# First layer of two expert mixtures: activations stationary, split rounded weights moving, the result turned by TensorE

## The chip, the cores and the metric

One core of one Trainium2 chip. The metric is the device time of one execution in microseconds, and the median of several runs is compared.

## The reference

Causal block attention, then a mixture of experts with a capacity, then a second mixture for the tokens that a skip score lets through. All is float32.

```python
# attention: q, k, v (4, 8, 576, 64) -> x (2304, 512)
# mixture 1: N, D, E, F = 2304, 512, 8, 1024; capacity N // E * 2
logits = x @ w_gate
expert_idx = np.argmax(logits, axis=1)        # one expert per token
h = np.maximum(np.einsum('ecd,edf->ecf', disp, w1), 0.0)
y = np.einsum('ecf,efd->ecd', h, w2)
out[i] = gate_w[i] * y[expert_idx[i], pos[i]]
# mixture 2, on the rows with x @ w_skip > 0
h = np.maximum(xc[mask] @ w1[e], 0.0)
y[mask] = gate_w[mask, None] * (h @ w2[e])
out[do_compute] = xc + y
```

## The kernel before

Attention puts its rows, routed to experts, into a queue in memory; each mixture (phase 0 and phase 1) then takes the rows of the queue in tiles of 128, expert after expert, and the number of tiles of an expert is read from a table while the kernel runs. The first layer of a tile (`hidden`) is float32: 128x128 pieces of w1 are stationary, the transposed rows xT move, and the hidden values come out transposed, as the second layer needs them. The second layer (`values_of`) is three rounded products: w2 and the hidden values are each split into a high and a low part, 128x128 pieces of the hidden values stationary and 512 columns of w2 moving. ScalarE rounds (`split_w2`, `relu`), VectorE subtracts to get the low part, and at the first tile of an expert the 2 MB of its w2 are split in four quarters while TensorE is in the first layer. In phase 0 each tile also routes the rows of the tile before it for the second mixture (`transpose_y`, `chunk_logits`, `add_logits`, `ranks_y`, with some twenty small VectorE operations). Weights lie in four raw slots in SBUF and are reloaded by SyncE behind the experts that are done. The first two tiles of each phase stand outside the loops.

Of the kernel before, what the change touches and what calls it, by code (L numbers as in the profile page):

```python
# [5 lines left out]
def attention_moe_moe_kernel(nc, q, k, v, w_gate, w1, w2, capacity, w_skip, w_gate2, w1b, w2b, out):  # L6
# [9 lines left out]
    f32r = mybir.dt.float32r  # L16
# [46 lines left out]
    assert B == WSLOT and NPAIR == DC == FC // 2  # L63
# [38 lines left out]
    with ctx:  # L102
# [7 lines left out]
        w1s = [sb(f"w1_{i}", [P, DC, F]) for i in range(WSLOT - 1)]  # L110
# [54 lines left out]
        tables = sb("tables", [P, 3 * 192])  # L165

        tabf, *tabs = [tables[:, n * 192:(n + 1) * 192] for n in range(3)]
# [8 lines left out]
        attention.enter_context(nc.sbuf_tensor("w2_first", [P, WSLOT - 2, FC, D], fp32))  # L176
# [21 lines left out]

        w2all = sb("w2all", [P, WSLOT, FC, D])
        w1s.append(sb("w1_last", [P, DC, F]))  # L200
        w2s = [w2all[:, i, :, :] for i in range(WSLOT)]
# [18 lines left out]
        lg2p = ps[:, 5, 0:E + 1].rearrange("p (g e) -> p g e", g=1)  # L220
        lgTp = ps[:, 7, 0:P]
        rk2p = ps[:, 6, 0:2 * E].rearrange("p (g e) -> p g e", e=E)
# [9 lines left out]
        w1_loaded = [sem(f"w1_loaded{i}") for i in range(WSLOT)]  # L232
        w2_loaded = [sem(f"w2_loaded{i}") for i in range(WSLOT)]
# [22 lines left out]
        class Phase:  # L256

            def __init__(self, n):
# [5 lines left out]
                self.weights_here, self.w2_hi_ready, self.w2_split = [  # L264
                    sem(f"{what}_{n}") for what in ("weights_here", "w2_hi_ready", "w2_split")]
# [20 lines left out]
        T_N, T_CUM, T_PAD, T_ROW, T_SLOT, T_FIRST = range(6)  # L286
# [12 lines left out]
        def load_w(eng, phase, e, slot, nth):  # L299

            a, c = ((w1, w2), (w1b, w2b))[phase]
            eng.dma_start(w1s[slot][:, :, :], a[e, :, :].rearrange("p (c f) -> p c f", f=F)
                          ).then_inc(w1_loaded[slot], 16)

            eng.dma_start(w2s[slot][:, :, :], c[e, :, :].rearrange("p (c d) -> p c d", d=D)
                          ).then_inc(w2_loaded[slot], 16)


# [9 lines left out]
        def _(sp):  # L318
# [9 lines left out]
            def load_quarter_w1(e, u):  # L328
                sp.dma_start(w1s[e][:, u, :], w1[e, :, u * F:(u + 1) * F]).then_inc(w1_loaded[e], 16)

            def load_quarter_w2(e, u):
                sp.dma_start(w2s[e][:, 2 * u:2 * u + 2, :],
                             w2[e, :, 2 * u * D:(2 * u + 2) * D].rearrange("p (c d) -> p c d", d=D)
                             ).then_inc(w2_loaded[e], 16)
# [25 lines left out]
            for pair in range(PAIRS):  # L360
# [11 lines left out]
                if b < WSLOT - 1:  # L372
                    load_quarter_w1(b, u)
                if b < WSLOT - 2:
                    load_quarter_w2(b, u)
# [11 lines left out]
            def reload(slot, nth):  # L387

                sp.wait_ge(w1_loaded[slot], FIRSTLOAD + LOAD * (nth - 1))
                sp.wait_ge(w2_loaded[slot], FIRSTLOAD + LOAD * (nth - 1))  # L390

            before = [(w2_loaded[slot], FIRSTLOAD) for slot in range(WSLOT)]

            def replace(phase, e):

                slot = e % WSLOT
                done = sp.value_load(tab(phase, T_CUM, e + 1), min_val=0, max_val=NT)
                if e < WSLOT:  # L400
                    tiles = sp.value_load(tab(phase, T_N, e + WSLOT), min_val=0, max_val=NT)
                reload(slot, 2 * phase + e // WSLOT + 1)
                for last in before:
                    sp.wait_ge(*last)
                before[:] = [(w2_loaded[slot], FIRSTLOAD + LOAD * (2 * phase + e // WSLOT + 1))]
                sp.wait_ge(ph[phase].tile_done, done + 1)
                if e < WSLOT:

                    sp.sem_inc(carried, 1)

                    with sp.If(tiles > 0):
                        load_w(sp, phase, e + WSLOT, slot, 2 * phase + 2)
                    with sp.Else():
                        sp.sem_inc(w1_loaded[slot], 16)
                        sp.sem_inc(w2_loaded[slot], 16)
                else:
                    load_w(sp, 1, slot, slot, 3)

            for phase in range(2):
# [7 lines left out]
                if phase == 0:  # L427

                    sp.wait_ge(p.loaded, 16 * (RING - 1))
                    for u in range(NPAIR):  # L430
                        load_quarter_w2(WSLOT - 2, u)
                    for u in range(NPAIR):
                        load_quarter_w1(WSLOT - 1, u)
                        load_quarter_w2(WSLOT - 1, u)
# [4 lines left out]
                for e in range(E - 1 if phase == 0 else WSLOT):  # L439
                    replace(phase, e)  # L440
            for phase in range(2):
                sp.wait_ge(ph[phase].padded, 16 * E)
            for slot in range(WSLOT):
                reload(slot, 4)
# [3 lines left out]
        def _(pool):  # L448
# [147 lines left out]
            for phase in range(2):  # L596
# [40 lines left out]

                pool.sem_inc(p.y_copied, 1)
# [21 lines left out]
                total = pool.value_load(tab(phase, T_CUM, E), min_val=FIRSTS, max_val=NT)  # L660
                if phase:
                    scatter_out(0)
# [11 lines left out]
                with pool.If(total > FIRSTS):  # L674
                    with pool.Fori(FIRSTS, total) as t:
# [3 lines left out]
                        load_rows(row_of(t + RING), ds(t % RING, 1))  # L679
                        if phase == 0:  # L680
                            scatter_values(t)
                        else:
                            scatter_out(t)
# [103 lines left out]
        def _(dve):  # L787
# [156 lines left out]
            def split_first(eighth):  # L944
                dve.wait_ge(first_hi_ready, eighth + 1)
                ins = vec.tensor_tensor(w2_lo[:, eighth, :].bitcast(f32r), w2s[0][:, eighth, :], w2_hi[:, eighth, :], ALU.subtract)
                if eighth % 2:
                    ins.then_inc(ph[0].w2_split, 1)
# [61 lines left out]
            n_, cum_, pad_, row_, over, tmp = [tabf[:, r, :] for r in range(6)]  # L1010
# [9 lines left out]
            def make_table(phase):  # L1020
# [8 lines left out]
                for k_, to, of in ((1, over[:, E:], tmp), (2, tmp[:, E:], over), (4, cum_, tmp)):  # L1029
# [3 lines left out]
                vec.tensor_scalar(tabs[phase][:, T_CUM, 1:E + 1], cum_[:, 1:E + 1], float(FIRSTS), None, ALU.add)  # L1033
                link(vec.scalar_tensor_tensor(out=tmp[:, 0:E], in0=n_[:, 0:E], scalar=-float(P), in1=onward[:, :],
# [12 lines left out]
                link(vec.tensor_copy(tabs[phase][:, T_SLOT, :], over))  # L1047
                link(vec.tensor_tensor(tabs[phase][:, T_FIRST, 1:32], over[:, 1:32], over[:, 0:31], ALU.not_equal))
                link(vec.scalar_tensor_tensor(out=tabs[phase][:, T_FIRST, :], in0=over, scalar=float(E),
                                              in1=tabs[phase][:, T_FIRST, :], op0=ALU.is_lt, op1=ALU.mult))  # L1050
                if phase == 0:
                    link(vec.tensor_scalar(over, tile_no[:, 0, :], 1.0, cum_[:, E:E + 1], ALU.add, ALU.is_equal))
                    vec.tensor_scalar(hold[:, :], over, 16.0 * FIRSTS, 16.0, ALU.mult, ALU.add)
                    vec.tensor_scalar(tabs[0][:, T_PAD, BUT_ONE:BUT_ONE + 1], cum_[:, E:E + 1], float(FIRSTS - 1), None, ALU.add)

                link(vec.scalar_tensor_tensor(out=tabs[phase][:, T_N, E:2 * E], in0=tabs[phase][:, T_CUM, 0:E], scalar=32.0,
                                              in1=tabs[phase][:, T_N, 0:E], op0=ALU.mult, op1=ALU.add))
                signal(p.table_ready, 1)(vec.tensor_scalar(tabs[phase][:, T_SLOT, :], tabs[phase][:, T_SLOT, :],
                                                           WSLOT - 1, None, ALU.bitwise_and))
# [18 lines left out]
            for phase in range(2):  # L1078
# [6 lines left out]
                def split_w2(slot, before, quarters=range(4), of=p):  # L1085

                    for n in quarters:
# [3 lines left out]
                                          w2_hi[:, chunks, :].unsqueeze(1), ALU.subtract).then_inc(of.w2_split, 1)  # L1091
# [7 lines left out]
                def route_begin(value):  # L1099
# [33 lines left out]
                def look_ahead(t):  # L1133
                    dve.sem_inc(carried, 1)
                    return (dve.value_load(tabs[phase][0:1, T_SLOT, ds(t + 1, 1)], min_val=0, max_val=WSLOT - 1),
                            dve.value_load(tabs[phase][0:1, T_FIRST, ds(t + 1, 1)], min_val=0, max_val=1))

                def split_next(t, slot, first_tile):
                    with dve.If(first_tile > 0):
                        split_w2(ds(slot, 1), t * 4 + 4)  # L1140
                    with dve.Else():

                        dve.sem_inc(p.w2_split, 4)

                def tile(t):
                    ahead = look_ahead(t)
# [16 lines left out]
                    split_next(t, *ahead)  # L1163
# [22 lines left out]
                dve.sem_inc(p.w2_split, 4)  # L1186
# [22 lines left out]
        def _(act):  # L1209
# [46 lines left out]
            def split_first(eighth):  # L1256
                if eighth == 0:
                    act.wait_ge(w2_loaded[0], FIRSTLOAD)
                sc.activation(w2_hi[:, eighth, :].bitcast(f32r), w2s[0][:, eighth, :], ACT.Copy).then_inc(first_hi_ready, 1)
# [31 lines left out]

# [424 lines left out]
```

## Time and profile before

| | |
|---|---|
| median of 3 runs | 662.22 us (661.84 to 663.06) |
| the profiled execution | 663.4 us, span 661.8 us |
| PE busy | 642.2 us, 97% of the span |
| PEld busy | 561.3 us, 85% |
| DVE busy | 370.6 us, 56% |
| ACT busy | 268.5 us, 41% |
| POOL busy | 214.9 us, 32% |
| L1567 (first layer) PE | 159.5 us x1344, and 86.3 us x704 |
| L1575 (second layer) PE | 104.6, 100.3 and 99.9 us, x256 each |
| chain that ended last | PE 82%, DVE 7%, DMA 4%, issue 3% |

PE is TensorE's matmuls, PEld its weight loads, which overlap them; DVE is VectorE, ACT ScalarE, POOL GpSimd. Matmuls are pipelined, so a busy time in a row is longer than the distance between two starts.

### The profile page before, as it was taken

To read this page: it belongs to the slowest core of one execution; us is meant where nothing else is said; L and a number is where in the kernel's file an instruction comes from. 1 tells how busy PE (TensorE), PEld (TensorE's weight loads), DVE (VectorE), ACT (ScalarE), POOL (GpSimd) and SP (SyncE) were. 2 spreads that over 40 slices of the span, in tenths; PEclk is the share of its full clock that TensorE was granted. 3 is DMA by queue.
4 is the path that set the end of the run, shared out by engine and by line. 5 is a ranking of instruction groups with operands and counts; after the bars stand their busy time and mean duration, and the time that the engine had idled before them with its cause. 6 is when DMAs were issued, how large, how long until landed. Compare 5 with 4: busy or idle time off the path is not lost.

```text
span 661.8 us, 16469 instructions
## 1 busy us (share of the span) xinstructions
PE 642.2 (97%) x5360; PEld 561.3 (85%) x5361; DVE 370.6 (56%) x1033; ACT 268.5 (41%) x657; POOL 214.9 (32%) x336
## 2 busy tenths in 40 slices
PE   7999999999999999999999999999999999999997
PEld 6788777777778888999888889987889998999996
DVE  4887998997887533377444366335611561411144
ACT  4676666666652122255221144224121542321142
POOL 6654457457340322232222223221212321121112
PEclk7999999999999999999999999999999999999999
DMA  7845747536321658113511078850482789411101
GB/s 245 216 160 169 263 152 225 185 122 198 113 75 52 173 182 311 33 39 105 222 32 32 32 285 323 348 222 35 149 326 66 301 327 370 160 48 48 32 18 35
DMA packets 30621, 106.38 MB, mean 161 GB/s; under 512 B 7214, under 2 KB 7726, under 8 KB 28017
## 3 DMA queue, kind: packets, MB, share of 16 engines
q1 hardware_dynamic: 20512, 81.55, 34.8%
q0 software_dynamic: 8912, 22.36, 10.2%
q10 hardware_dynamic: 1152, 1.87, 0.9%
q8 instruction: 28, 0.46, 0.3%
q14 instruction: 17, 0.13, 0.1%
HBM read 83.96 MB, written 28.63 MB: 170 GB/s over the span
## 4 chain that ended last, share of the span: by engine, by line
PE 82%; DVE 7%; DMA 4%; issue 3%; POOL 2%; ACT 1%; ACTq 0%; POOLq 0%; DVEq 0%
PE ps L1567 32%; PE ps L1575 25%; PE ps L1472 6%; PE ps L1416 5%; PE ps L1447 4%; PE ps L1479 3%; DVE negmax L827 2%; DMA rows<-queue 2%; PE ps L1539 2%; PE ps L1407 2%; PE ps L1545 1%; PE ps L1440 1%; PE ps L1553 1%; DMA queue<-pad 1%; ACT probs L1242 1%
## 5 line engine op out<-in xcount | busy, mean ns | idle before, releaser
L1567 PE MATMUL ps<-xT,w 128*128 128x128 f32 x1344 | 159.5, 276 | 1.2 <-issue 1.0
L1567 PEld LDWEIGHTS ps<-xT,w 128*128 128x128 f32 x1344 | 155.2, 192 | 5.0 <-issue 3.0
L1575 PE MATMUL ps<-w_hi,hT_hi 128*128 128x512 f32 x256 | 104.6, 409 | 1.2 <-DVE hT_lo L1096 1.2
L1575 PE MATMUL ps<-w_lo,hT_hi 128*128 128x512 f32 x256 | 100.3, 392 | 0.0
L1575 PE MATMUL ps<-w_hi,hT_lo 128*128 128x512 f32 x256 | 99.9, 390 | 0.0
L1242 ACT ACTIVATE probs<-ps,negmax 128x128 f32<-128x128 f32 (+3 forms) x128 | 66.1, 525 | 50.6 <-DVE negmax L827 50.5
L1567 PE MATMUL ps<-xT,w_last 128*128 128x128 f32 x704 | 86.3, 277 | 0.0
L1567 PEld LDWEIGHTS ps<-xT,w_last 128*128 128x128 f32 x704 | 82.3, 192 | 3.0 <-issue 2.2
L1308 ACT ACTIVATE hT_hi<-ps 128x512 fp32r<-128x512 f32 x64 | 38.0, 593 | 115.1 <-PE ps L1567 115.1
L1096 DVE SCALAR_TENSOR_TENSOR hT_lo<-ps,hT_hi 128x512 fp32r<-128x512 f32 x64 | 44.2, 691 | 63.2 <-ACT hT_hi L1308 60.3
L544 POOL DMA_INDIRECT out<-xs,idxo x32 | 37.4, 1168 | 110.7 <-DVE xs L1129 103.2
L1303 ACT ACTIVATE w_hi<-w2all 128x1024 fp32r (+1 forms) x48 | 47.0, 1046 | 62.1 <-PE ps L1575 56.2
L1090 DVE TENSOR_TENSOR w_lo<-w2all,w_hi 128x1024 fp32r<-128x1024 f32 x48 | 58.2, 1272 | 8.5 <-ACT w_hi L1303 8.4
L827 DVE TENSOR_REDUCE negmax<-ps 128x2 f32<-128x256 f32 (+1 forms) x64 | 51.1, 819 | 16.9 <-PE ps L1428 16.8
L1575 PEld LDWEIGHTS ps<-w_hi,hT_hi 128*128 128x128 f32 x256 | 48.1, 188 | 11.1 <-issue 2.5
L1575 PEld LDWEIGHTS ps<-w_lo,hT_hi 128*128 128x128 f32 x256 | 48.0, 188 | 10.7
L1314 ACT ACTIVATE xs<-rows 128x514 f32 (+1 forms) x30 | 18.8, 627 | 92.4 <-PE ps L1575 71.0
L544 POOL DMA_INDIRECT queue<-xs,idxq x37 | 38.1, 1031 | 54.8 <-DVE idxq L779 14.1
L1575 PEld LDWEIGHTS ps<-w_hi,hT_lo 128*128 128x128 f32 x256 | 48.2, 188 | 8.4
L604 POOL DMA_DIRECT2D rows<-queue x36 | 20.4, 568 | 95.3 <-issue 58.8
L1447 PE MATMUL ps<-ident,probs 128*128 128x128 f32 x320 | 46.6, 286 | 2.4 <-DVE rows L846 1.5
L625 POOL COPY xs<-xs 128x514 f32<-128x514 f32 x16 | 9.8, 612 | 107.8 <-DVE idxo L782 106.9
(190 smaller groups left out, 964.7 us busy)
## 6 DMA issues: line engine op xcount, KB each, us to landing
w2all<-in_moe_w SPq DMA_DIRECT2D x10, 2048.0 KB, 13.3
w<-in_moe_w SPq DMA_DIRECT2D x7, 2048.0 KB, 8.3
rows<-queue POOLq DMA_DIRECT2D x36, 257.0 KB, 3.0
w2all<-in_moe_w SPq DMA_DIRECT2D x16, 512.0 KB, 6.9
w<-in_moe_w SPq DMA_DIRECT2D x12, 512.0 KB, 4.7
w_last<-in_moe_w SPq DMA_DIRECT2D x3, 2048.0 KB, 9.2
vn<-in_v SPq DMA_DIRECT2D x16, 320.0 KB, 3.1
out<-pad SPq DMA_DIRECT2D x4, 1152.0 KB, 7.8
```

The costliest lines, as they stand in the source:

```text
L544: pool.indirect_dma_start(table[:, :], bass.IndirectOffsetOnAxis(ap=index, axis=0), rows, None, bounds_check=last_row, oob_is_err=False).t ...
L827: last = vec.tensor_reduce(out=negmax[:, g % 2, i, :], in_=scores[g % 2][:, :, BEGIN[tile]:BEGIN[tile] + EXT[tile]], axis=AX.X, op=ALU.max ...
L1090: vec.tensor_tensor(w2_lo[:, chunks, :].bitcast(f32r).unsqueeze(1), w2all[:, slot, chunks, :], w2_hi[:, chunks, :].unsqueeze(1), ALU.subtr ...
L1096: vec.scalar_tensor_tensor(out=hT_lo[:, hs, :].bitcast(f32r), in0=hTp[half], scalar=0.0, in1=hT_hi[:, hs, :], op0=ALU.max, op1=ALU.subtrac ...
L1242: last = sc.activation(probs[g % 2][:, h, cols], scores[g % 2][:, h, cols], ACT.Exp, bias=negmax[:, g % 2, i, h:h + 1], accum_out=sums[:, ...
L1303: sc.activation(w2_hi[:, chunks, :].bitcast(f32r).unsqueeze(1), w2all[:, of, chunks, :], ACT.Copy).then_inc(p.w2_hi_ready, 1)
L1308: sc.activation(hT_hi[:, 4 * half:4 * half + 4, :].bitcast(f32r), hTp[half], ACT.Relu).then_inc(p.h_copied, 1)
L1416: mm(scores[g % 2][:, h, BEGIN[tile]:BEGIN[tile] + c], q_[own, tile * P:(tile + 1) * P].bitcast(f32r), k_[own, 0:c].bitcast(f32r), start=( ...
L1447: last = tr(ptp[:, h, c * P:(c + 1) * P], probs[g % 2][:, h, c * P:(c + 1) * P], ident[:, :])
L1472: last = mm(op[own, to:to + EXT[tile] - tile * P], vn[par][:, h, c, :], rhs, start=(c == 0), stop=(c == tile))
L1567: last = mm(hTp[j // 4][:, j % 4, :], w1s[slot][:, c, j * P:(j + 1) * P], xT[:, c, :], start=(c == 0), stop=(c == DC - 1))
L1575: last = mm(yp, h_[:, j, :].bitcast(f32r), w_[:, j, :].bitcast(f32r), start=(j + n == 0), stop=(j == FC - 1 and n == 2))
```

## The change

The first layer of every tile but the first two of each phase is turned round. The rows' transpose is split into xT_hi and xT_lo (ScalarE rounds, VectorE subtracts), w1 is split into w1_hi and w1_lo, and three rounded products with the rows stationary and 512 columns of w1 moving give the hidden values row by row in two PSUM halves. ScalarE copies each half with the ReLU to `hs`, TensorE turns it by four 128x128 transposes, and from there the second layer goes on as before. The split of the next expert's w1 stands at the end of the tile before (four pieces; VectorE does two before and two after `finish_tile`), and it is also done once for the third tile of each phase (`T_BEGIN`). The second half of w2's low part goes from VectorE to GpSimd. The raw slots of w1 and of w2 go from four to two each, and a slot is reloaded once its weights are split. Three of the router's PSUM banks become one. TensorE's loop goes over tiles in place of experts.

```diff
-    WSLOT = 4
+    WSLOT = 2
...
-        w1s = [sb(f"w1_{i}", [P, DC, F]) for i in range(WSLOT - 1)]
+        w1all = sb("w1all", [P, WSLOT, DC, F])
+        w2all = sb("w2all", [P, WSLOT, FC, D])
...
+        w1_hi, w1_lo = sb("w1_hi", [P, DC, F]), sb("w1_lo", [P, DC, F])
+        xT_hi, xT_lo = sb("xT_hi", [P, DC, P]), sb("xT_lo", [P, DC, P])
+        hs = sb("hs", [P, F])
...
+        hp = [ps[:, 6 + half, :] for half in range(2)]
...
+                p, x = ph[phase], E * phase + e
+                free = sp.value_load(tab(phase, T_CUM, T_FREE + e), min_val=FIRSTS, max_val=NT)
+                tiles = sp.value_load(tab(phase, T_N, e + WSLOT), min_val=0, max_val=NT) if e + WSLOT < E else None
+                sp.wait_ge(w1_loaded, weights_loaded(x + 1))
+                if e == 0:
+                    sp.wait_ge(w1_first, FIRSTLOAD)
+                    sp.wait_ge(p.h_ready, 2 * FIRSTS)
+                sp.wait_ge(p.w1_split, free * 4)
+                sp.sem_inc(carried, 1)
+                load_behind(x, w1_loaded, w1all, (w1, w1b), tiles)
+                sp.wait_ge(w2_loaded, weights_loaded(x + 1))
+                if e == 0:
+                    sp.wait_ge(w2_first, FIRSTLOAD)
+                sp.wait_ge(p.w2_split, free * 2)
+                sp.sem_inc(carried, 1)
+                sp.wait_ge(p.w2_tail, free * 2)
+                sp.sem_inc(carried, 1)
+                load_behind(x, w2_loaded, w2all, (w2, w2b), tiles)
...
+                def split_w2(t):
+                    first_tile, expert = flag_of(pool, phase, T_FIRST, t), expert_of(pool, phase, t)
+                    with pool.If(first_tile > 0):
+                        for n in range(2, 4):
+                            chunks = slice(2 * n, 2 * n + 2)
+                            pool.wait_ge(p.w2_hi_ready, t * 4 + (n + 1))
+                            carry()
+                            g.tensor_tensor(w2_lo[:, chunks, :].bitcast(f32r).unsqueeze(1), w2all[:, ds(expert & 1, 1), chunks, :],
+                                            w2_hi[:, chunks, :].unsqueeze(1), ALU.subtract).then_inc(p.w2_tail, 1)
+                    with pool.Else():
+                        pool.sem_inc(p.w2_tail, 2)
...
+                link(vec.tensor_copy(tabs[phase][:, T_BEGIN, :], tabs[phase][:, T_FIRST, :]))
+                link(vec.tensor_scalar(tabs[phase][:, T_BEGIN, FIRSTS:FIRSTS + 1], over[:, FIRSTS:FIRSTS + 1], float(E), None, ALU.is_lt))
...
+                def split_w1(slot, t, pieces):
+                    for n in pieces:
+                        dve.wait_ge(p.w1_hi_ready, t * 4 + (n + 1))
+                        vec.tensor_tensor(w1_piece(w1_lo, n).bitcast(f32r), w1all[:, slot, :, n * (F // 4):(n + 1) * (F // 4)].rearrange("p s c f -> p (s c) f"),
+                                          w1_piece(w1_hi, n), ALU.subtract).then_inc(p.w1_split, 1)
+                def split_w2(slot, before, quarters=range(2), of=p):
                     for n in quarters:
                         dve.wait_ge(of.w2_hi_ready, before + (n + 1))
                         chunks = slice(2 * n, 2 * n + 2)
                         vec.tensor_tensor(w2_lo[:, chunks, :].bitcast(f32r).unsqueeze(1), w2all[:, slot, chunks, :],
-                                          w2_hi[:, chunks, :].unsqueeze(1), ALU.subtract).then_inc(of.w2_split, 1)
+                                          w2_hi[:, chunks, :].unsqueeze(1), ALU.subtract).then_inc(of.w2_split if n < 2 else of.w2_tail, 1)
+                def split_x(t):
+                    dve.wait_ge(p.x_copied, t + 1)
+                    vec.tensor_tensor(xT_lo[:, :, :].bitcast(f32r), xTp, xT_hi[:, :, :], ALU.subtract).then_inc(p.x_split, 1)
...
                     router2.mark_live()
+                    router2.shift(signal(p.shifted, value))
                     router2.drop_others(signal(p.onehot, value))
-                    router2.shift(signal(p.shifted, value))
...
+                    first_tile, begins, slot = flag_of(dve, phase, T_FIRST, t + 1), flag_of(dve, phase, T_BEGIN, t + 1), expert_of(dve, phase, t + 1) & 1
                     if phase == 0:
                         find_begun(count2[:, 0:1])
...
                     if phase == 0:
                         route_begin(t)
                     split_h(1, t * 2 + 2)
+                    split_x(t + 1)
                     if phase == 0:
                         route_end(t)
+                        dve.sem_inc(carried, 1)
+                    with dve.If(begins > 0):
+                        split_w1(ds(slot, 1), t + 1, range(2))
+                    with dve.Else():
+                        dve.sem_inc(p.w1_split, 2)
+                    if phase == 0:
                         dve.wait_ge(p.y_taken, t)
                     else:
                         dve.wait_ge(p.scattered, t * 16 + ENDPADS)
                     finish_tile(t)
                     dve.sem_inc(carried, 1)
-                    split_next(t, *ahead)
+                    with dve.If(begins > 0):
+                        split_w1(ds(slot, 1), t + 1, range(2, 4))
+                    with dve.Else():
+                        dve.sem_inc(p.w1_split, 2)
+                    with dve.If(first_tile > 0):
+                        split_w2(ds(slot, 1), t * 4 + 4)
+                    with dve.Else():
+                        dve.sem_inc(p.w2_split, 2)
...
+                def round_x(value):
+                    act.wait_ge(p.x_transposed, value)
+                    sc.activation(xT_hi[:, :, :].bitcast(f32r), xTp, ACT.Copy).then_inc(p.x_copied, 1)
+                def split_w1(slot, pieces=range(4)):
+                    for n in pieces:
+                        sc.activation(w1_piece(w1_hi, n).bitcast(f32r), w1all[:, slot, :, n * (F // 4):(n + 1) * (F // 4)].rearrange("p s c f -> p (s c) f"),
+                                      ACT.Copy).then_inc(p.w1_hi_ready, 1)
+                def copy_hidden(t, half):
+                    act.wait_ge(p.hidden_ready, t * 2 + (half + 1))
+                    sc.activation(hs[:, half * (F // 2):(half + 1) * (F // 2)], hp[half], ACT.Relu).then_inc(p.hidden_copied, 1)
+                def begin_expert(t):
+                    begins, expert = flag_of(act, phase, T_BEGIN, t), expert_of(act, phase, t)
+                    act.sem_inc(carried, 1)
+                    with act.If(begins > 0):
+                        act.wait_ge(w1_loaded, weights_loaded(expert + E * phase))
+                        act.sem_inc(carried, 1)
+                        split_w1(ds(expert & 1, 1))
+                    with act.Else():
+                        act.sem_inc(p.w1_hi_ready, 4)
...
-                    act.wait_ge(p.weights_here, t + 1)
-                    act.sem_inc(carried, 1)
...
+                def begin_values(t, first_tile, expert, quarters):
+                    with act.If(first_tile > 0):
+                        act.wait_ge(w2_loaded, weights_loaded(expert + E * phase))
+                        act.sem_inc(carried, 1)
+                        split_w2(ds(expert & 1, 1), quarters)
+                    with act.Else():
+                        act.sem_inc(p.w2_hi_ready, 2)
...
+                begin_expert(FIRSTS)
                 total = act.value_load(tab(phase, T_CUM, E), min_val=FIRSTS, max_val=NT)
                 with act.If(total > FIRSTS):
                     with act.Fori(FIRSTS, total) as t:
-                        slot = act.value_load(tabs[phase][0:1, T_SLOT, ds(t, 1)], min_val=0, max_val=WSLOT - 1)
-                        first_tile = act.value_load(tabs[phase][0:1, T_FIRST, ds(t, 1)], min_val=0, max_val=1)
+                        first_tile, expert = flag_of(act, phase, T_FIRST, t), expert_of(act, phase, t)
                         begin_tile(t)
-                        with act.If(first_tile > 0):
-                            split_w2(ds(slot, 1))
-                        with act.Else():
-                            act.sem_inc(p.w2_hi_ready, 4)
+                        begin_values(t, first_tile, expert, range(0, 2))
                         copy_next(t, ds((t + 1) % RING, 1))
-                        relus(t)
-                        end_tile(t)
+                        copy_hidden(t, 0)
+                        if phase == 0:
+                            copy_yT(t)
+                            act.sem_inc(carried, 1)
+                        begin_values(t, first_tile, expert, range(2, 4))
+                        relu(t, 0)
+                        copy_hidden(t, 1)
+                        if phase == 0:
+                            copy_lgT(t)
+                        round_x(t + 2)
+                        relu(t, 1)
+                        if phase == 0:
+                            router_exp(1, p.shifted, p.exps, t)
+                        begin_expert(t + 1)
...
-                def tile(t, slot, late=False):
-                    pe.wait_ge(p.x_copied, t + 1)
-                    hidden(range(0, 4), slot)
+                def hidden_rows(t, half, parts):
+                    for part in parts:
+                        for n, (x_, w_) in enumerate(((xT_hi, w1_hi), (xT_lo, w1_hi), (xT_hi, w1_lo))):
+                            last = mm(hp[half], x_[:, part, :].bitcast(f32r), w_[:, part, half * (F // 2):(half + 1) * (F // 2)].bitcast(f32r),
+                                      start=(part + n == 0), stop=(part == DC - 1 and n == 2))
+                    if part == DC - 1:
+                        last.then_inc(p.hidden_ready, 1)
+                def transpose_h(t, half):
+                    pe.wait_ge(p.hidden_copied, t * 2 + (half + 1))
+                    for j in range(4):
+                        last = tr(hTp[half][:, j, :], hs[:, (4 * half + j) * P:(4 * half + j + 1) * P], ident[:, :])
+                    last.then_inc(p.h_ready, 1)
+                def weights_split(t, pieces):
+                    pe.wait_ge(p.w1_split, t * 4 + pieces)
+                    carry()
+                def tile(t):
+                    pe.wait_ge(p.x_split, t + 1)
+                    carry()
+                    weights_split(t, 2)
+                    hidden_rows(t, 0, range(DC))
+                    weights_split(t, 4)
                     if phase == 0:
                         transpose_y(t)
-                        hidden(range(4, 6), slot)
+                    hidden_rows(t, 1, range(2))
+                    transpose_h(t, 0)
+                    hidden_rows(t, 1, range(2, DC))
+                    if phase == 0:
                         chunk_logits(t)
-                        hidden(range(6, 7), slot)
-                        add_logits(t)
-                        hidden(range(7, FC), slot)
                     else:
                         pe.wait_ge(p.y_copied, t + 1)
                         carry()
-                        hidden(range(4, FC), slot)
-                    if not late:
-                        transpose_x(t + 2)
+                    transpose_x(t + 2)
+                    if phase == 0:
+                        transpose_h(t, 1)
+                        add_logits(t)
+                    values_here(t, 0)
+                    values_of(range(0, 1))
+                    if phase:
+                        transpose_h(t, 1)
+                    values_of(range(1, 3))
+                    if phase == 0:
+                        ranks_y(t)
+                    values_of(range(3, 4))
+                    values_here(t, 1)
+                    values_of(range(4, FC)).then_inc(p.tile_done, 1)
...
-                with pe.Fori(0, E // WSLOT) as eo:
-                    for slot in range(WSLOT):
-                        both = pe.value_load(tabs[phase][0:1, T_N, ds(eo * WSLOT + (E + slot), 1)], min_val=32, max_val=32 * 31 + 31)
-                        n_e = both & 31
-                        with pe.If(n_e > 0):
-                            pe.wait_ge(w1_loaded[slot], eo * LOAD + (FIRSTLOAD + 2 * LOAD * phase))
-                            carry()
-                            pe.wait_ge(w2_loaded[slot], eo * LOAD + (FIRSTLOAD + 2 * LOAD * phase))
-                            carry()
-                            with pe.Fori(0, n_e) as te:
-                                t = pe.snap(te + (both >> 5))
-                                pe.sem_inc(p.weights_here, 1)
-                                tile(t, slot)
+                total = pe.value_load(tab(phase, T_CUM, E), min_val=FIRSTS, max_val=NT)
+                with pe.If(total > FIRSTS):
+                    with pe.Fori(FIRSTS, total) as t:
+                        tile(t)
```

## Rows read from the trace of the kernel before

**Rows 1.** Timeline of PE, 500 to 520 us, one tile of phase 1.

```profile
506.28 0.60 PE L1539 MATMUL ps<-ident,xs 128*128 128x128 f32 x4
506.64 0.47 PE L1575 MATMUL ps<-w_hi,hT_hi 128*128 128x512 f32 x1
...
512.21 7.30 PE L1567 MATMUL ps<-xT,w 128*128 128x128 f32 x64
519.35 0.60 PE L1539 MATMUL ps<-ident,xs 128*128 128x128 f32 x4
```

**Rows 2.** The page's costliest groups: the rounding and the subtraction of w2.

```profile
L1303 ACT ACTIVATE w_hi<-w2all 128x1024 fp32r (+1 forms) x48 | 47.0, 1046 | 62.1 <-PE ps L1575 56.2
L1090 DVE TENSOR_TENSOR w_lo<-w2all,w_hi 128x1024 fp32r<-128x1024 f32 x48 | 58.2, 1272 | 8.5 <-ACT w_hi L1303 8.4
```

**Rows 3.** Timeline of DVE, 424 to 446 us, the routing within a tile of phase 0.

```profile
433.44 0.17 DVE L716 TENSOR_REDUCE small<-ps 128x1 f32<-128x8 f32 x1 [2.47 <-PE ps L1558]
...
438.13 0.16 DVE L760 TENSOR_TENSOR count<-count,ps 128x8 f32<-128x8 f32 x1
```

More of the change, by code:

```diff
@@ L297, in pad_ends, with weights_loaded, expert_of, flag_of @@
                 eng.dma_start(queues[phase][ds(row, P), :], pad[:, :]).then_inc(padded, 16)
[L299 to L306, printed above, removed]
+        def weights_loaded(x):
+            return x * LOAD + (FIRSTLOAD - LOAD)
+        def expert_of(eng, phase, t):
+            return eng.value_load(tabs[phase][0:1, T_EXPERT, ds(t, 1)], min_val=0, max_val=E)
+        def flag_of(eng, phase, row, t):
+            return eng.value_load(tabs[phase][0:1, row, ds(t, 1)], min_val=0, max_val=1)
+        def w1_piece(w, n):
+            return w[:, :, n * (F // 4):(n + 1) * (F // 4)]
         def heads_of(a, pair):
@@ L385, in _ @@
             load_firsts(0, NI * 16 * (B - 1))
[L387 to L394, printed above, removed]
-            def replace(phase, e):
[L398 to L417, printed above, removed]
@@ new lines, in load_behind, with load @@
+            def load_behind(x, loaded, to, sources, tiles):
+                def load():
+                    sp.dma_start(to[:, (x + WSLOT) % WSLOT, :, :], sources[(x + WSLOT) // E][(x + WSLOT) % E, :, :].rearrange("p (c n) -> p c n", n=to.shape[-1])
+                                 ).then_inc(loaded, 16)
+                if tiles is None:
+                    load()
+                else:
+                    with sp.If(tiles > 0):
+                        load()
+                    with sp.Else():
+                        sp.sem_inc(loaded, 16)
@@ L426, in _ @@
                 sp.wait_ge(p.table_ready, 1)
[L427 to L434, printed above, removed]
                 if phase == 1:
@@ L438, in _ @@
                     replace(0, E - 1)
-                for e in range(E - 1 if phase == 0 else WSLOT):
+                for e in range(E - 1 if phase == 0 else E - WSLOT):
                     replace(phase, e)
@@ L1562, in ranks_y, with hidden @@
                     router_ranks(1, rk2p, p.ranks)
-                def hidden(js, slot):
+                def hidden(js):
                     for j in js:
                         for c in range(DC):
-                            last = mm(hTp[j // 4][:, j % 4, :], w1s[slot][:, c, j * P:(j + 1) * P], xT[:, c, :],
+                            last = mm(hTp[j // 4][:, j % 4, :], w1all[:, 0, c, j * P:(j + 1) * P], xT[:, c, :],
                                       start=(c == 0), stop=(c == DC - 1))
@@ L1605, in tile, with second_tile @@
                         carry()
-                        hidden(range(4, FC), slot)
-                    if not late:
-                        transpose_x(t + 2)
+                    transpose_x(t + 2)
[12 more added lines that the diff above has]
+                    values_of(range(4, FC)).then_inc(p.tile_done, 1)
+                def second_tile():
+                    t = 1
+                    pe.wait_ge(p.x_copied, t + 1)
+                    hidden(range(0, 4))
+                    if phase == 0:
+                        transpose_y(t)
+                        hidden(range(4, 6))
+                        chunk_logits(t)
+                        hidden(range(6, 7))
+                        add_logits(t)
+                        hidden(range(7, FC))
+                    else:
+                        pe.wait_ge(p.y_copied, t + 1)
+                        hidden(range(4, FC))
                     values_here(t, 0)
@@ L1615, in tile @@
                     values_of(range(4, 6))
-                    if late:
-                        transpose_x(t + 2)
+                    transpose_x(t + 2)
                     values_of(range(6, FC)).then_inc(p.tile_done, 1)
```

126 lines of the change are left out of this document (56 added, 70 removed).

## The prediction

> TensorE bounds both mixtures: the two layers follow each other almost without a gap, so what its own instruction stream loses is a gain, and every wait put into it is a loss.
>
> In a tile the 24 matmuls of the second layer take 512.21 - 506.64 = 5.57 us, and the float32 first layer takes 519.35 - 512.21 = 7.14 us [rows 1]. The new first layer has 24 matmuls of the same form, 5.5 us, and eight transposes. Four take 506.64 - 506.28 = 0.36 us [rows 1], so eight take about 0.8 with their changes of operand. That leaves a gain of 0.8 us a tile. There are 2048/64 = 32 tiles, of which 28 are changed: -22 us.
>
> Against it stand new waits. In phase 0 the logits now come just ahead of the second layer, and VectorE's routing, which lasts 438.29 - 433.44 = 4.9 us in all [rows 3], stands around the split of the hidden values: about 0.3 us in each of some 17 tiles, +5 us. At an expert's first tile TensorE must have the split w1. Four roundings take 4.2 us and four subtractions 5.1 us [rows 2], and they can start only some 2.5 us into the second layer of the tile before. In phase 0 the routing stands ahead of them on VectorE, so I expect a wait of 2.5 us there, and 0.9 us in phase 1, where only the last two pieces come late. 44 roundings are 11 changes of expert, and the third tile of each phase adds two: 6 at 2.5 and 7 at 0.9, +21 us. The loads should stay hidden. Sum: -22 + 5 + 21 = +4 us.
>
> The strongest way to the other side is that the splits and the routing fit beside the second layer, with 8 us of waits in all: 662 - 22 + 8 = 648 us.
>
> I predict 666 us, 8 times in 10 between 649 and 682 us. Chances: faster 0.38, the same 0.08, slower 0.54.

## The result: 53 us slower, and the profile after

The changed kernel takes 715.63 us (median of four runs, 714.87 to 716.86) against 662.33 us (four runs as well). The ratio is 1.0806, 95% interval 1.0787 to 1.0824. Its profiled execution has a span of 714.0 us.

The page of the changed kernel: the span, PE's, DVE's, ACT's and POOL's lines of the 40 slices, and the groups of the two layers and of the splits.

```profile
span 714.0 us, 16068 instructions
PE 641.2 (90%) x4464; PEld 509.1 (71%) x4464; DVE 434.0 (61%) x1099; ACT 351.4 (49%) x765; POOL 265.2 (37%) x358
...
PE   7999999999999799878999879998769889899985
...
PEclk8999999999999999999999999999979999999999
...
L1647 PE MATMUL ps<-w_hi,hT_hi 128*128 128x512 f32 x256 | 108.3, 423 | 17.5 <-POOL w_lo L651 8.9
L1663 PE MATMUL ps<-w_hi,xT_hi 128*128 128x512 f32 x224 | 96.4, 430 | 30.0 <-DVE w_lo L1111 30.0
...
L1111 DVE TENSOR_TENSOR w_lo<-w1all,w_hi 128x1024 fp32r<-128x1024 f32 x52 | 63.7, 1265 | 17.4 <-ACT w_hi L1336 7.7
...
L651 POOL TENSOR_TENSOR w_lo<-w2all,w_hi 128x1024 fp32r<-128x1024 f32 x22 | 52.0, 2384 | 23.2 <-ACT w_hi L1365 15.6
```

PE's busy time hardly moved, 642.2 before and 641.2 us after, while the span grew by 52.2 us. In these terms the loss is idle time of TensorE, 714.0 - 641.2 = 73 us where it was 661.8 - 642.2 = 20 us. The equal busy times hide two things: the new form needs less of TensorE, and TensorE ran slower in places. The mean granted clock was 0.994 before and 0.977 after; in the run below with both splits cut it was 0.989, and the same instructions kept PE busy for 630.1 us. The new first layer (L1663) waits 30.0 us for w1's low part; the second layer (L1647) waits for GpSimd, which appears among its releasers for the first time. A subtraction of 1024 columns takes 1265 ns on VectorE and 2384 ns on GpSimd.

The waits of PE in the changed kernel, for the two mixtures (what it waited for: us in total, times, longest).

```profile
PE ps L1663 <- DVE w_lo L1111: 30.0, 16, 5.0
PE ps L1647 <- POOL w_lo L651: 8.9, 6, 1.5
PE ps L1560 <- DVE ohb L760: 6.6, 7, 1.1
PE ps L1647 <- POOLq L654: 6.0, 1, 6.0
```

They sum to 51.5 us; in the kernel before, the longest wait in the mixtures was 1.0 us. The third row is the router's rank matmul; the fourth is a bare signal on GpSimd's queue, given where there is nothing to split.

The distances between the starts of two tiles' first layers, from PE's timeline of both kernels, say where in time it is. A tile is "plain" if neither it nor the one behind it begins an expert, since the distance takes in the wait at the next start. Tiles are numbered from 0 through both phases, 0 to 16 and 17 to 31.

| tile | before | after |
|---|---|---|
| phase 0, plain | 14.46 | 14.16 |
| phase 1, plain | 13.07 | 12.45 |
| phase 0, two expert changes in a row and the tile before them (tiles 11 to 13) | 44.87 | 53.13 |
| phase 1, one expert change and the tile before it (tiles 24, 25) | 26.32 | 28.59 |
| second and third tile of phase 0 | 30.34 | 36.81 |
| second and third tile of phase 1 | 26.81 | 39.71 |

The new form is faster in every plain tile. All that is lost lies at the 11 changes of expert (5 in phase 0, 6 in phase 1) and at the third tile of each phase, where w1 is split for the first time.

### The profile page after: what moved, and what is told of

Its sections match the earlier page's. It is cut to its first block, busy times and chain, and to the rows that moved or that the text cites. A ratio compares the mean times of both kernels' runs of the same rounds, so it can differ in the third digit from the quotient of the medians.

```text
span 714.0 us, 16068 instructions
## 1 busy us (share of the span) xinstructions
PE 641.2 (90%) x4464; PEld 509.1 (71%) x4464; DVE 434.0 (61%) x1099; ACT 351.4 (49%) x765; POOL 265.2 (37%) x358
## 4 chain that ended last, share of the span: by engine, by line
PE 62%; DVE 13%; issue 9%; POOL 6%; DMA 4%; POOLq 2%; ACT 2%; DVEq 1%; ACTq 0%
PE ps L1647 18%; PE ps L1663 17%; PE ps L1544 5%; PE ps L1488 4%; PE ps L1519 4%; DMA rows<-queue 3%; PE ps L1671 3%; PE ps L1551 2%; PE ps L1639 2%; DVE negmax L847 2%; POOL w_lo L651 2%; PE ps L1611 2%; DVE w_lo L1111 1%; PE ps L1479 1%; DVE eq L746 1%
## 5 line engine op out<-in xcount | busy, mean ns | idle before, releaser
L1647 PE MATMUL ps<-w_hi,hT_hi 128*128 128x512 f32 x256 | 108.3, 423 | 17.5 <-POOL w_lo L651 8.9
L1663 PE MATMUL ps<-w_hi,xT_hi 128*128 128x512 f32 x224 | 96.4, 430 | 30.0 <-DVE w_lo L1111 30.0
L1647 PE MATMUL ps<-w_lo,hT_hi 128*128 128x512 f32 x256 | 101.1, 395 | 0.0
L1647 PE MATMUL ps<-w_hi,hT_lo 128*128 128x512 f32 x256 | 100.7, 393 | 0.0
L1663 PE MATMUL ps<-w_lo,xT_hi 128*128 128x512 f32 x224 | 91.3, 408 | 0.0
L1663 PE MATMUL ps<-w_hi,xT_lo 128*128 128x512 f32 x224 | 90.6, 404 | 0.0
L1663 PEld LDWEIGHTS ps<-w_hi,xT_hi 128*128 128x128 f32 x224 | 44.0, 197 | 45.5 <-issue 38.5
L1111 DVE TENSOR_TENSOR w_lo<-w1all,w_hi 128x1024 fp32r<-128x1024 f32 x52 | 63.7, 1265 | 17.4 <-ACT w_hi L1336 7.7
L1647 PEld LDWEIGHTS ps<-w_hi,hT_hi 128*128 128x128 f32 x256 | 48.5, 190 | 35.6 <-issue 27.2
L1341 ACT ACTIVATE hs<-ps 128x512 f32<-128x512 f32 x56 | 33.4, 596 | 66.8 <-PE ps L1663 66.8
L651 POOL TENSOR_TENSOR w_lo<-w2all,w_hi 128x1024 fp32r<-128x1024 f32 x22 | 52.0, 2384 | 23.2 <-ACT w_hi L1365 15.6
L1336 ACT ACTIVATE w_hi<-w1all 128x1024 fp32r x52 | 50.8, 1048 | 16.2 <-issue 15.1
L1647 PEld LDWEIGHTS ps<-w_lo,hT_hi 128*128 128x128 f32 x256 | 48.4, 189 | 10.9
L1647 PEld LDWEIGHTS ps<-w_hi,hT_lo 128*128 128x128 f32 x256 | 48.8, 191 | 7.3
```

Source lines behind the costliest of these rows:

```text
L651: g.tensor_tensor(w2_lo[:, chunks, :].bitcast(f32r).unsqueeze(1), w2all[:, ds(expert & 1, 1), chunks, :], w2_hi[:, chunks, :].unsqueeze(1) ...
L1111: vec.tensor_tensor(w1_piece(w1_lo, n).bitcast(f32r), w1all[:, slot, :, n * (F // 4):(n + 1) * (F // 4)].rearrange("p s c f -> p (s c) f") ...
L1336: sc.activation(w1_piece(w1_hi, n).bitcast(f32r), w1all[:, slot, :, n * (F // 4):(n + 1) * (F // 4)].rearrange("p s c f -> p (s c) f"), AC ...
L1341: sc.activation(hs[:, half * (F // 2):(half + 1) * (F // 2)], hp[half], ACT.Relu).then_inc(p.hidden_copied, 1)
L1647: last = mm(yp, h_[:, j, :].bitcast(f32r), w_[:, j, :].bitcast(f32r), start=(j + n == 0), stop=(j == FC - 1 and n == 2))
L1663: last = mm(hp[half], x_[:, part, :].bitcast(f32r), w_[:, part, half * (F // 2):(half + 1) * (F // 2)].bitcast(f32r), start=(part + n == 0 ...
```

## Why a change of expert costs so much: the trace of one

VectorE's timeline in the changed kernel around the expert change at 326.44 us, and behind it the two rows of GpSimd there.

```profile
316.57 0.17 DVE L737 TENSOR_TENSOR eq<-ps,small 128x8 f32<-128x8 f32 x1
316.78 1.52 DVE L746 TENSOR_TENSOR eq<-eq,prefer 128x8 f32<-128x8 f32 x1
318.33 0.16 DVE L747 TENSOR_REDUCE small<-eq 128x1 f32<-128x8 f32 x1
...
323.02 0.16 DVE L780 TENSOR_TENSOR count<-count,ps 128x8 f32<-128x8 f32 x1
323.70 2.59 DVE L1111 TENSOR_TENSOR w_lo<-w1all,w_hi 128x1024 fp32r<-128x1024 f32 x2 [0.52 <-DVE count L780]
...
327.67 2.36 DVE L1111 TENSOR_TENSOR w_lo<-w1all,w_hi 128x1024 fp32r<-128x1024 f32 x2 [0.52 <-DVE xs L1157]
329.94 2.35 DVE L1119 TENSOR_TENSOR w_lo<-w2all,w_hi 128x1024 fp32r<-128x1024 f32 x2
```

```profile
313.55 4.73 POOL L651 TENSOR_TENSOR w_lo<-w2all,w_hi 128x1024 fp32r<-128x1024 f32 x2 [2.74 <-ACT w_hi L1365]
...
323.41 0.61 POOL L630 COPY xs<-xs 128x514 f32<-128x514 f32 x1 [5.13 <-DVE idxo L802]
```

Two things are to be seen. The split of w1 stands behind the whole routing and begins at 323.70, when TensorE is at the end of the tile before; it waits 2.6 us for the first two pieces. And the little operation L746, 8 columns from two SBUF operands, takes 1.52 us in place of 0.17: it ends at 318.30, when GpSimd's subtraction ends (313.55 + 4.73 = 318.28). An operation with an operand in PSUM just ahead of it (L737), within the same subtraction of GpSimd, is not held: 0.17 us. The Trainium skill, "SBUF — State Buffer", section "🔬 SBUF: two separate sides", says that a VectorE instruction with two SBUF inputs and a GpSimd instruction that reads SBUF take one port pair in turn, each for its whole length. The trace agrees.

Windows of the changed kernel there: the end of the wait, the stretch behind it, and the rest of the tile; in the last row, the stretch behind the wait of the tile before. Each row has its length, the busy time of PE, PEld, DVE, ACT and POOL, the granted clock as a share of 2.4 GHz, the DMA share and GB/s.

```profile
323.80:326.40 2.60, 0.04 (x1) 0.00 (x0) 2.56 (x4) 2.60 (x4) 1.28 (x3) 0.96 0.00 0
326.44:329.60 3.16, 3.16 (x8) 2.49 (x9) 2.64 (x3) 0.99 (x2) 1.27 (x3) 0.50 0.23 83
329.60:343.50 13.90, 12.51 (x71) 9.35 (x69) 9.39 (x27) 5.53 (x10) 5.41 (x4) 1.00 0.25 77
...
307.24:310.40 3.16, 2.97 (x12) 2.14 (x12) 2.64 (x3) 1.15 (x3) 1.27 (x3) 1.00 0.12 42
```

After 2.6 us without work, TensorE ran for 3.1 us at 0.50, 1.2 GHz. That is another candidate for a cause. It does not follow each such wait: of the five waits of 2.6 us in phase 0, three had such a stretch behind them (from 288, 326 and 422 us) and two had not (307.24, the last row, and 402.89). The theories put on record were A, w1's split comes late on VectorE (with the clock behind it); B, GpSimd's share of w2's split; C, the loads into two raw slots.

## Experiments: the two splits, taken away one by one

**GpSimd's subtractions cut.**

```diff
-  g.tensor_tensor(w2_lo[:, chunks, :]..., w2all[:, ds(expert & 1, 1), chunks, :], w2_hi[:, chunks, :]...
+  g.tensor_tensor(w2_lo[:, chunks, 0:8]..., w2all[:, ds(expert & 1, 1), chunks, 0:8], w2_hi[:, chunks, 0:8]...
```

> The changed kernel with GpSimd's subtractions for the second half of w2's low part cut to 8 of 512 columns (so that product is not the reference's). Theory A: only the 8.9 us of waits on GpSimd and the 6.6 us of waits on the routing that GpSimd holds up go, about 700 us. Theory B: about 675 us. Theory C: 715 us.

Measured: 700.52 us, ratio 1.0585 (1.0561 to 1.0610). The waits on the router's ranks went from 6.6 to 1.1 us and those on GpSimd's pieces went away; the 6 us wait on the bare signal stayed (6.5 us). As A expected, 15 us; the waits that went are 6.6 - 1.1 + 8.9 = 14.4 us of them. At the same place of the first expert change in this run, the little operation L746 took 0.17 us again:

```profile
297.25 0.17 DVE L746 TENSOR_TENSOR eq<-eq,prefer 128x8 f32<-128x8 f32 x1
```

**w1's low subtractions cut in the loops.**

```diff
-  vec.tensor_tensor(w1_piece(w1_lo, n)..., w1all[:, slot, :, n * (F // 4):(n + 1) * (F // 4)]..., w1_piece(w1_hi, n), ALU.subtract)
+  few = slice(n * (F // 4), n * (F // 4) + (F // 4 if isinstance(t, int) else 8))
+  vec.tensor_tensor(w1_lo[:, :, few]..., w1all[:, slot, :, few]..., w1_hi[:, :, few], ALU.subtract)
```

> The changed kernel with the subtractions of w1's low part cut to 8 of 256 columns a piece inside the tile loops (whole for the third tile of each phase, so those waits of 5.0 and 4.1 us stay; the low product of the first layer is not the reference's). Theory A, VectorE late with w1: 5 changes of expert in phase 0 lose 2.6 us of start wait and up to 0.8 us in the middle, 6 in phase 1 up to 1.9 us each: 716 - 17 - 8 = about 690 us. Theory B, GpSimd's tail bounds an expert's first tile just behind it, so that PE only waits there instead: 705 us or more.

Measured: 708.0 us, ratio 1.0683 (1.0650 to 1.0716), 8 us of 53 and not the 26 of A; B had said 705 us or more. The waits of PE in this run show where the rest went.

```profile
PE ps L1561 <- DVE ohb L760: 12.1, 7, 2.5
PE ps L1648 <- POOL w_lo L651: 10.7, 6, 1.9
PE ps L1664 <- DVE w_lo L1112: 10.5, 5, 5.0
PE ps L1648 <- POOLq L654: 5.6, 1, 5.6
PE ps L1648 <- DVE hT_lo L1130: 5.0, 8, 0.9
```

The waits on w1 fell from 30.0 to 10.5 us, but those on the ranks doubled (6.6 to 12.1) and those on GpSimd grew (8.9 to 10.7): TensorE comes earlier to a signal that is no earlier. The two causes lie one behind the other, so a cut made while the other is in place does not show what it is worth, and A as stated does not hold for this run. The third tile of each phase keeps its split here and in all runs below; no run measures a kernel without it, so its price is read from waits.

## Experiments: GpSimd's part alone, and its place in the queue

**The kernel before with only the second half of w2's low part moved to GpSimd.**

```diff
-  split_w2(ds(slot, 1), t * 4 + 4)                       # VectorE, four quarters
+  split_w2(ds(slot, 1), t * 4 + 4, range(2))             # VectorE, two
...
   load_rows(row_of(t + RING), ds(t % RING, 1))           # GpSimd's loop
+  split_w2(t)                                            # two quarters, or a bare signal
```

The second half gets a semaphore of its own, as in the changed kernel.

> The kernel before with one part of the change alone: the second half of w2's low part on GpSimd, all work done. Theory A: the float32 first layer of 7.1 us leaves GpSimd the time, 662 us, or up to 669 us with the wait behind the row load at the third tile of phase 1. Theory B, two pieces of 2.4 us on GpSimd are too slow by themselves: 1.5 us at each of 11 changes of expert, 678 us.

Measured: 712.88 us, ratio 1.0751 (1.0702 to 1.0800). One small part of the change, put into the old kernel with its float32 first layer and four raw slots, costs 50 us there, as much as the whole change. Both theories had underrated it. The waits of PE in this run:

```profile
PE ps L1592 <- POOL w_lo L647: 14.6, 6, 3.0
PE ps L1592 <- POOLq L650: 13.0, 2, 6.6
PE ps L1505 <- DVE ohb L757: 8.7, 6, 2.1
```

GpSimd's timeline at the third tile of phase 0 in the same run:

```profile
242.15 0.60 POOL L604 DMA_DIRECT2D rows<-queue  x1
242.73 0.22 POOL L610 COPY xs<-rows 128x2 f32 x1
253.14 0.57 POOL L604 DMA_DIRECT2D rows<-queue  x1 [10.19 <-issue]
```

GpSimd takes its instructions in order. It stands 10.2 us before the load of 253.14, which by the code waits for an earlier load of rows, and the signal for the second layer stands behind it although that tile has nothing to split; TensorE waited for it until 254.73. The kernel before had such slow loads too (the longest took 11.5 us), but there nothing of TensorE stood behind them.

**The same with GpSimd's split ahead of the load.**

```diff
+  split_w2(t)
   pool.wait_ge(p.loaded, t * 16 + 16 * (RING - FIRSTS))
   load_rows(row_of(t + RING), ds(t % RING, 1))
-  split_w2(t)
```

> The kernel before with the second half of w2's low part on GpSimd, as in the run of 712.9 us, but put ahead of GpSimd's load of the row tile four tiles on; all work done. If most of those 50 us are the order of GpSimd's queue (two waits of 6.5 us on a bare signal, and pieces that start late behind the load), 675 to 685 us. If they are the two pieces of 2.4 us themselves: 695 us or more.

Measured: 678.32 us, ratio 1.0239 (1.0215 to 1.0262). So 34.6 of the 50 us were the place of these two statements in the queue, with the slower clock that followed some of the waits (mean granted clock 0.974 there, 0.991 here). Of the 16 us that remain, 6.3 are again a bare signal: at the third tile of phase 1 TensorE still waits 4.0 us for one, behind row loads that stand ahead of GpSimd's loop, and that tile takes 19.9 us in place of 13.6. The rest are waits on the slower pieces (5.3 us) and on the ranks that GpSimd holds up (5.1 us, 1.0 before).

**The changed kernel with that order.** The edit is the same.

> The changed kernel with GpSimd's part of the split of w2 put ahead of the load of the row tile four tiles on, all work done. If the wait of 6 us at the third tile of phase 1 is GpSimd's order (its signal stands behind a load of rows that takes 10 us beside 2 MB loads of weights), it goes with the half-clock stretch behind it: 708 us. If the weights themselves come late there: 715 us.

Measured: 701.70 us, ratio 1.0572 (1.0548 to 1.0596), 14 us less, more than the 708 us expected. The wait on the bare signal is gone, with the slow-clock stretch behind it (the tile took 14.2 us in place of 21.9, of which 6.0 were the wait), and the 1.5 us waits on GpSimd's pieces in phase 1 too, since the pieces begin earlier.

**With the order mended, each split cut.** These two runs and one with both cuts complete the square.

> The changed kernel with GpSimd's part ahead of its row load and its subtractions cut to 8 of 512 columns (that product is not the reference's); the split of w1 whole. With the run of all cuts at 669.3 us this gives the price of w1's split where nothing of GpSimd is in the way. Theory A, the split of w1 is the larger cause: 690 to 694 us, so 21 to 25 us for it. If GpSimd is the larger: under 685 us.

> The changed kernel with GpSimd's part ahead of its row load and whole, and w1's low subtractions in the loops cut to 8 of 256 columns (the low product of the first layer is not the reference's). With 669.3 us for all cuts this gives the price of GpSimd's share alone. Theory A: 680 to 688 us, 11 to 19 us for it. If the two are the same wait counted twice, both this run and the one beside it come near 701 us, as the changed kernel with GpSimd's order alone.

> The changed kernel with both cuts in the loops (w1's low part and GpSimd's share of w2's; those products are not the reference's), and GpSimd's part ahead of its row load. What is left against the kernel before is the new form itself and the splits at the third tile of each phase. Theory A and B together: phase 0 gains 15 tiles at 0.3 us, phase 1 13 at 0.6 us, and the two third tiles cost 7 and 5 us: 662 - 12 + 12 = 662 us, up to 668 us. Theory C, loads from two raw slots come late: 675 us or more.

| | w1's low part whole | cut in the loops |
|---|---|---|
| as changed | 715.63 | 708.0 |
| GpSimd's subtractions cut only | 700.52 | |
| GpSimd's order mended | 701.70 | 681.56 |
| order mended, GpSimd's subtractions cut | 692.63 | 669.31 |

The ratios of the last four are 1.0572, 1.0292 (1.0274 to 1.0310), 1.0453 (1.0432 to 1.0474) and 1.0101 (1.0081 to 1.0121). With the queue mended the splits almost add up, and both runs came out within what A expected: w1 is worth 701.70 - 681.56 = 20 us or 692.63 - 669.31 = 23 us, GpSimd's share 701.70 - 692.63 = 9 us or 681.56 - 669.31 = 12 us. With the queue as changed the w1 cut gave 8. The table also divides the 53 us of the change: 715.63 - 692.63 = 23 us for all that hangs on GpSimd's part, 23 us for w1's subtractions in the loops, and 669.31 - 662.33 = 7 us for the rest. With both cuts the rest of the loss is seen in the run's waits of PE:

```profile
PE ps L1664 <- DVE w_lo L1112: 12.7, 8, 4.9
PE ps L1648 <- DVE hT_lo L1130: 5.1, 6, 0.9
```

The first line is mostly the third tile of each phase (4.9 and 4.1 us), where the split was left whole; no transfer of weights appears as a wait of PE. ScalarE's rounding waited for a load of w1 three times, 3.2 us in all, and at the first change of phase 1 such a wait of 1.1 us stands ahead of a wait of TensorE of 1.3 us. Theory C expected 675 us or more and falls. 669 us was just above what A and B together expected, 662 to 668 us. This kernel keeps all the rest of the change too, the two raw slots, the router's single PSUM bank and the loop over tiles; these were not taken apart.

## Experiments: three attempts to move the work, and the clock

**GpSimd's share back on VectorE.**

```diff
-  split_w2(ds(slot, 1), t * 4 + 4)              # VectorE: two quarters
+  split_w2(ds(slot, 1), t * 4 + 4, range(4))    # all four; GpSimd's part goes
```

> The changed kernel with GpSimd's half of w2's low part given back to VectorE, all work done. Theory A: VectorE is the engine that is late at an expert's first tile and gets 2.5 us more there, ahead of the split of the hidden values: the waits on GpSimd go and longer ones on VectorE come, 720 to 730 us. Theory B: under 705 us.

Measured: 716.87 us, ratio 1.0829 (1.0808 to 1.0849), as the changed kernel and a little under A's range. Its waits of PE:

```profile
PE ps L1655 <- DVE w_lo L1102: 27.0, 17, 5.0
PE ps L1639 <- DVE hT_lo L1120: 22.2, 11, 2.2
```

GpSimd's waits are gone and 22.2 us on the hidden values' low part are there instead, about 2 us at each of 11 changes. VectorE has no room for it, as A expected. So in the changed kernel the move to GpSimd was no worse than leaving the work where it was, and with GpSimd's order mended it is 15 us better (701.70 us).

**w1's first pieces ahead of the end of the routing**, on VectorE and on ScalarE.

```diff
+  with dve.If(begins > 0): split_w1(ds(slot, 1), t + 1, range(2))
   if phase == 0: route_end(t)
-  with dve.If(begins > 0): split_w1(ds(slot, 1), t + 1, range(2))
...
+  begin_expert(t + 1)                           # ScalarE: the rounding
   if phase == 0: router_exp(1, p.shifted, p.exps, t)
-  begin_expert(t + 1)
```

> The changed kernel with the split of w1's first two pieces put ahead of the end of the routing on VectorE, and the rounding of w1 ahead of the router's exponential on ScalarE, all work done. Theory A: the wait at the start of an expert's first tile in phase 0 falls from 2.6 to about 1 us and no longer costs the clock, while the routing behind it delays the later pieces: about 708 us. Theory B or C: 715 us, as the changed kernel.

Measured: 720.49 us, ratio 1.0861 (1.0831 to 1.0891), slower by 5 us, where neither theory had it. The wait at the tile's start went away and one of 3.9 us came in its middle, before the transposes of y: the routing must end before the finished tile can be written, and the last pieces of w1 stand behind that. The order moved the wait from 2.6 us at the start to 3.9 us in the middle; it did not take it away.

**Filler for the clock.**

```diff
+  with pe.If(begins > 0):                       # phase 0, ahead of the wait for w1
+      for _ in range(24):
+          tr(hp[0][:, 0:P], ident[:, :], ident[:, :])
```

> The changed kernel with 24 transposes of the identity (2.2 us at full clock) on TensorE ahead of the wait for w1's split, at the tiles of phase 0 whose expert begins. If the stretch at half the granted clock that follows a wait of 2.6 us comes of the wait, five such stretches go, each worth about 1.5 us: 708 us. If it does not: 716 us or more.

Measured: 714.70 us, ratio 1.0773 (1.0749 to 1.0797). The mean granted clock rose from 0.977 to 0.991, but the time fell by 1 us, not by 8. The expectation had counted five stretches; there were three behind the waits of 2.6 us, and one at the third tile of phase 0, and all four are gone. A window of this run that answers to the second of those above:

```profile
325.78:329.00 3.22, 2.98 (x13) 2.14 (x12) 2.70 (x3) 1.20 (x3) 1.34 (x3) 1.00 0.22 82
```

The clock is 1.00 there. The three tiles that had begun with a slow stretch became 0.55 to 0.66 us shorter (tile 5 went from 19.88 to 19.22 us), the third tile of phase 0 0.74 us, and the two that had none stayed at 19.2 us. At full clock TensorE comes earlier to the middle of the tile and waits 0.7 us there for w1's last pieces. So a stretch that runs half as fast for 3.1 us, some 1.5 us of work, cost about 0.6 us here: most of it was hidden because VectorE was behind anyway. Elsewhere it cost more: at the third tile of phase 1, 1.8 us went beside the wait of 6.0 when GpSimd's order was mended.

**Filler and GpSimd's order together**, in the changed kernel.

> The changed kernel with GpSimd's part of the split ahead of its row load and with 24 transposes of the identity on TensorE ahead of the wait for w1 in phase 0; all work done. The clock alone gave about 1 us, since VectorE sets the pace of an expert's first tile whatever TensorE's clock: 700 us. If the half-clock stretches cost by themselves: 694 us.

Measured: 698.31 us, ratio 1.0559 (1.0516 to 1.0602), between the two expectations and 3 us under the same kernel without the filler; the runs of the two overlap (696.83 to 702.46 and 701.17 to 703.34). The best version of the change that does all the work is still 36 us slower than the kernel before. One that keeps the float32 first layer for an expert's first tile, and splits w1 during it, was not tried.

## Why the prediction was wrong

The forecast was 666 us, with 649 to 682 us as its range, and slower than before as the likelier side. The side was right; the size, +4 us for a measured +53 us, was not.

- **The main cause: the split work at each change of expert became longer than the tile that had to hide it, and part of it went into GpSimd's queue, where the second layer's signal stands behind loads.** At a change of expert in phase 0 VectorE's six pieces took 2.59 + 2.36 + 2.35 = 7.3 us and began only behind the routing of the tile. TensorE's idle time grew from 20 to 73 us. The 53 us come apart as follows. With GpSimd's subtractions cut and its part put ahead of its row load, the kernel took 692.6 us, 23 us less. With w1's low subtractions in the loops cut as well, it took 669.3 us, another 23 us less. The last 7 us are what the new form and the rest of the change leave.
- **The step that failed most was a term that was missing.** The prediction added up a gain of the new form, waits of the routing and waits on w1's split, and had no line for GpSimd, though the change moves half of w2's low part there. In the changed kernel this is worth the first 23 us above, 14 of them by the order of two statements (701.7 us with all work done and GpSimd's part ahead of its row load). That part alone, in the kernel before, made it 712.9 us, and put ahead of the row load there, 678.3 us. A piece takes 2384 ns on GpSimd against 1265 ns on VectorE. The Trainium skill, "GPSIMD Engine Reference", section 4.1, gives about half the speed for operations of two inputs; the trace agrees (2384 / 1265 = 1.9). Giving this part back to VectorE did not help, 716.9 us: VectorE was already full there with w1, and 22.2 us of waits on the hidden values' low part took the place of those on GpSimd.
- **A second part of that term is that GpSimd holds VectorE up.** An operation of 8 columns with both operands in SBUF took 1.52 us in place of 0.17 and ended with GpSimd's subtraction; with GpSimd's subtractions cut it took 0.17 us again. The router's ranks came 1.1 us late at 5 changes; with the cut these waits fell from 6.6 to 1.1 us.
- **The split of w1 was the term that was foreseen, and nearly in size.** For the 11 changes the prediction had 5 waits of 2.5 us and 6 of 0.9, 18 us; the waits there summed to 22 us (2.6 us at each start in phase 0, 1.2 to 1.5 us a change in phase 1). With GpSimd's order mended, cutting w1's subtractions in the loops was worth 20 to 23 us. The third tile of each phase was under-priced: 2.5 and 0.9 us were expected and 5.0 and 4.1 us measured, since w1 is split there for the first time with little to hide it.
- **The gain was mis-sized.** It was 0.8 us a tile, less 0.3 us for routing in phase 0. Plain tiles gained 13.07 - 12.45 = 0.62 us in phase 1 and 14.46 - 14.16 = 0.30 us in phase 0. So the routing's 0.3 us was right, and the form gave 0.6 in place of 0.8: in a plain tile of phase 1 the second layer starts 0.16 us after TensorE is free, when the low part of the hidden values is ready, which now pass one more copy and a transpose. As an estimate from these tiles the gains sum to about 13 us (15 x 0.30 + 13 x 0.62), not 22 - 5 = 17.
- **The loads stayed almost hidden, as forecast.** With both splits cut and the two raw slots kept, the kernel took 669.3 us, and TensorE waited for no weights directly; ScalarE's rounding waited 3.2 us for them.
- **The effects do not add.** With GpSimd's order as in the change, cutting w1's subtractions gave 8 us; with its queue mended, 20 to 23. A sum of terms priced one by one gives neither.
- **The slower clock was a small cause.** After three of the five waits of 2.6 us TensorE ran at 0.50 of the clock for 3.1 us. Filler in these waits kept 1.00 and shortened each of those three tiles by about 0.6 us, and the kernel by 1 us of 716: another engine set the pace there.

## What to carry to other kernels

When a change gives an engine new work at the rare boundary (here an expert's first tile), lay out all engines' queues for that tile, in order, with durations, and ask for each signal to the bounding engine what stands ahead of it in its queue, even where it is a bare signal. A form that saves 0.3 to 0.6 us a tile and needs 5 us more of splitting for each expert, of which 20 to 23 us at 11 changes were not hidden, pays, as an estimate from these numbers, only with more tiles per expert (2 us lost at a change are won back in three to seven plain tiles); here there were 13 such splits in 28 tiles. To price one of two causes that lie behind each other, take the other away first, or make the whole square of four runs.

## What the runs showed of the hardware that was not expected

- An 8-column VectorE operation with two SBUF operands was held until a GpSimd subtraction ended, 1.52 us in place of 0.17; the operation just ahead of it, with an operand in PSUM, took 0.17.
- A subtraction of 128x1024 took 2384 ns on GpSimd and 1265 on VectorE.
- A row load of 257 KB, 3.0 us in the median, took 10.0 us beside 2 MB loads of weights (11.5 in the kernel before).
- After three of five waits of 2.6 us the granted clock was 0.50 for 3.1 us, after the other two it stayed 1.00, and after the waits of 1.5 us in phase 1 too; filler that kept it at 1.00 gave 1 us, as VectorE was behind.
